# The first batch's x: turned by VectorE behind a trip through DRAM, in place of TensorE's transposes

**Profile.** One profiled execution on the slowest core, in us unless ns is written; L12 is line 12 of the kernel. 1 busy time (PEld: TensorE's weight loads), 2 busy tenths in 40 slices (PEclk: granted clock), 3 DMA queues, 4 the chain that ended last, 5 costly groups with the idle time before them and its releaser, 6 DMA issues.

```text
span 653.1 us, 12899 instructions
## 1 busy us (share of the span) xinstructions
PE 642.6 (98%) x5038; PEld 626.4 (96%) x5038; DVE 412.7 (63%) x629; ACT 234.6 (36%) x493; POOL 144.9 (22%) x136
## 2 busy tenths in 40 slices
PE   7999999999999999999999999999999999999997
PEld 6899999999999999999999999999999999999997
DVE  8959858428667724775752721313976876876876
ACT  3755424214133332322332311212544533443533
POOL 7611422402222521123240353340020000000000
PEclk9999999999999999999999999999999999999999
DMA  6874744514455442364452382210024104100202
GB/s 183 236 207 136 183 118 112 144 38 145 108 136 123 109 118 89 96 146 112 117 151 49 107 322 82 73 49 0 1 73 171 48 1 151 67 1 2 74 0 74
DMA packets 117026, 67.75 MB, mean 104 GB/s; under 512 B 65280, under 2 KB 109824, under 8 KB 116960
## 3 DMA queue, kind: packets, MB, share of 16 engines
q1 hardware_dynamic: 115840, 63.63, 35.2%
q0 software_dynamic: 912, 3.16, 1.6%
q10 hardware_dynamic: 208, 0.10, 0.1%
HBM read 45.23 MB, written 21.63 MB: 102 GB/s over the span
## 4 chain that ended last, share of the span: by engine, by line
PE 94%; DVE 3%; issue 1%; POOL 1%; ACT 0%; DVEq 0%; POOLq 0%; ACTq 0%
PE bank L643 84%; PE bank L661 4%; PE bank L697 3%; PE bank L704 2%; PE bank L682 1%; PE bank L715 1%; DVE inv_p L1190 1%; DVE p_sb L1183 1%; DVE attn L1201 1%; POOL k_raw L586 0%; DVE conv_acc L1476 0%; PE bank L767 0%; DVE h_l L1352 0%; DVE g_sb L1428 0%; DVE g_l L1434 0%
## 5 line engine op out<-in xcount | busy, mean ns | idle before, releaser
L1352 DVE SCALAR_TENSOR_TENSOR h_l<-bank,h_h 128x384 fp32r<-128x384 f32 x96 | 52.6, 550 | 136.6 <-ACT h_h L1058 136.2
L1058 ACT ACTIVATE h_h<-bank 128x384 fp32r<-128x384 f32 x96 | 47.2, 492 | 199.9 <-PE bank L643 199.9
L643 PE MATMUL bank<-h_h,w_ch_h 128*128 128x384 f32 x288 | 98.9, 343 | 0.0
L643 PE MATMUL bank<-h_h,w_ch_l 128*128 128x384 f32 x288 | 96.4, 335 | 0.0
L643 PE MATMUL bank<-u_h,w_ch_l 128*128 128x384 f32 x288 | 96.3, 334 | 0.0
L643 PE MATMUL bank<-u_h,w_ch_h 128*128 128x384 f32 x288 | 96.2, 334 | 0.0
L643 PE MATMUL bank<-u_l,w_ch_h 128*128 128x384 f32 x288 | 96.2, 334 | 0.0
L582 POOL TENSOR_TENSOR q_sc<-q_raw,p_sb 128x512 f32<-128x512 f32 x24 | 31.7, 1320 | 158.9 <-DVE p_sb L1183 158.9
L643 PE MATMUL bank<-h_l,w_ch_h 128*128 128x384 f32 x288 | 65.6, 335 | 0.1
L1476 DVE SCALAR_TENSOR_TENSOR conv_acc<-h_sb,conv_sb,conv_acc 128x768 f32<-128x768 f32 x62 | 63.8, 1029 | 2.2
L643 PE MATMUL bank<-w_out_h,g_h 128*128 128x384 f32 x192 | 64.2, 335 | 0.1
(11 more groups left out here) (131 smaller groups left out, 1178.5 us busy)
## 6 DMA issues: line engine op xcount, KB each, us to landing
q_raw<-in_q_t SPq DMA_DIRECT2D x48, 96.0 KB, 2.8
k_raw<-in_k_t SPq DMA_DIRECT2D x48, 96.0 KB, 2.9
v_nat<-in_v_rows SPq DMA_DIRECT2D x24, 192.0 KB, 3.0
stage<-in_moe_w_ch SPq DMA_DIRECT2D x6, 768.0 KB, 4.8
z_scratch_h<-stage SPq DMA_DIRECT2D x24, 192.0 KB, 2.0
z_scratch_l<-z_out SPq DMA_DIRECT2D x24, 192.0 KB, 2.0
z_h<-z_scratch_h SPq DMA_DIRECT2D x4, 1152.0 KB, 6.1
z_l<-z_scratch_l SPq DMA_DIRECT2D x4, 1152.0 KB, 9.1
```

Source lines behind the costliest of these rows:

```text
L643: mm = pe.matmul(dst, stationary(a), moving(c), start=start and n == 0, stop=stop and n == len(parts_) - 1, **kw)
L1058: act.activation(h2_hl[0][n % 2][:, :], mix[3 + n % 2][:, 0:HALF], ACT.Relu).then_inc(h2_hi, 1)
L1352: dve.scalar_tensor_tensor(h2_hl[1][n % 2][:, :], mix[3 + n % 2][:, 0:HALF], 0.0, h2_hl[0][n % 2][:, :].bitcast(F32), ALU.max, ALU.subtrac ...
```

**Timings so far.**

| what | value |
|---|---|
| median of 3 runs | 657.08 us |
| the profiled execution | 655.31 us, span 653.1 us |
| TensorE matmuls busy | 642.6 us, 98% |
| VectorE busy | 412.7 us, 63% |
| ScalarE busy | 234.6 us, 36% |
| GpSimd busy | 144.9 us, 22% |
| mean DMA rate | 104 GB/s |
| chain that ended last | TensorE 94%, VectorE 3% |

**Computes.**

```python
# q, k, v, f_logit: (4, 8, 768, 48); x: (4, 768, 384)
f = 1.0 / (1.0 + np.exp(-f_logit))
for t in range(S):
    state = f[:, :, t, :, None] * state + np.einsum('bhd,bhe->bhde', k[:, :, t], v[:, :, t])
    y[:, :, t] = np.einsum('bhd,bhde->bhe', q[:, :, t], state)
x = y.transpose(0, 2, 1, 3).reshape(B, S, H * D)

# mixer: w_tok1 (768, 256), w_tok2 (256, 768), w_ch1 (384, 1536), w_ch2 (1536, 384)
h = np.maximum(x.transpose(0, 2, 1) @ w_tok1, 0.0) @ w_tok2
u = x + h.transpose(0, 2, 1)
x = u + np.maximum(u @ w_ch1, 0.0) @ w_ch2

# gated layer: w_in (384, 1024), conv_w (3, 1024), w_out (1024, 384)
h = np.maximum(x @ w_in, 0.0)
conv_out = sum(conv_w[k] * hp[:, k:k + S, :] for k in range(3))   # hp: h with a zero row at each end
out = (h / (1.0 + np.exp(-conv_out))) @ w_out
```

**Patch.** Batch 0 now takes the way of the other batches. SyncE stores and loads x among the loads of weights and of batch 1. VectorE turns three chunks between `judge_p` and `judge_y`, a fourth ahead of the flag (`TURNED_SOON`), and two behind the rests of the hidden layer; then it adds. The transposes on TensorE go, and the first token product's banks no longer hold x. GpSimd makes the rest of weight piece 2. The stores of x have a semaphore per chunk. The recurrence is adapted to the new layout.

```diff
@@ SyncE
             def x_load(b, c):
                 wait(sp, x_lo, NCH * b + c + 1)
-                wait(sp, x_stored, 16 * (NCH * (b - 1) + c + 1))
+                wait(sp, x_stored[c], 16 * (b + 1))
...
             values_load(0, 4)
+            x_store(0, 0)
             weight_load(0)
             values_load(0, 5)
+            x_store(0, 1)
+            x_load(0, 0)
             weight_load(1)
+            x_store(0, 2)
+            x_load(0, 1)
             for load in (f_load, k_load, q_load):
                 load(1, 0)
+            x_load(0, 2)
+            x_store(0, 3)
+            x_load(0, 3)
             weight_load(2)
+            x_store(0, 4)
+            x_store(0, 5)
+            x_load(0, 4)
+            x_load(0, 5)
+            weight_load(3)
             values_load(1, 0)
-            weight_load(3)
             chunk_loads(1, 1)
@@ GpSimd
                 low_of_x(0, c)
+            pool.wait_ge(even_hi, 2)
+            pool.tensor_tensor(PIECES[2][2], stage_view(2, 0), PIECES[2][1].bitcast(F32), ALU.subtract).then_inc(even_lo, 1)
@@ TensorE
-                for i in range(0 if is_first(b) else 2, NU):
+                for i in range(2, NU):
...
-                    if i == 5 and is_first(b):
-                        wait(pe, u_lo, 1)
-                    elif i == 5:
-                        wait(pe, u_sum, NU * (b - 1) + 1)
-                    for c in range(HCH if is_first(b) else 0):
-                        pe.matmul(mix[TOK2_BANK[i]][:, c * P:(c + 1) * P], x_full[:, half * HCH + c, d * P:(d + 1) * P],
-                                  ident[:, :], start=c == 0, stop=False, is_transpose=True, skip_group_check=True)
+                    if i == 5:
+                        wait(pe, u_sum, NU * b + 1)
@@ VectorE
             def turn_x(b, c):
-                wait(dve, x_cut[c], 16 * NBL * b)
+                wait(dve, x_cut[c], 16 * NBL * (b + 1))
                 dve.transpose(x_full[:, c, :], x_full[:, c, :]).then_inc(x_turned, 1)
...
                 if is_first(b):
-                    rest_of_weights(2)
+                    for c in range(TURNED_SOON, NCH):
+                        turn_x(b, c)
+                wait(dve, x_turned, NCH * (b + 1))
+                for i in range(NU):
+                    half, d = divmod(i, KD)
+                    x = turned_x(half, d)
+                    wait(dve, u_ps, NU * b + i + 1)
+                    dve.tensor_tensor(x, by_chunk(mix[TOK2_BANK[i]][:, 0:HALF]), x, ALU.add).then_inc(u_sum, 1)
+                    if 0 < i < 4:
+                        low_of_u(b, i - 1)
+                for d in range(KD):
+                    low_of_u(b, KD + d)
                 if is_first(b):
-                    for i in range(NU):
-                        low_of_u(b, i)
                     rest_of_weights(3)
...
             slot(0, "judge_p", 0)
+            for c in range(TURNED_SOON - 1):
+                turn_x(0, c)
             slot(0, "judge_y", 0)
             rest_of_weights(1)
+            turn_x(0, TURNED_SOON - 1)
             slot(0, "flag", 0)
```

**Forecast.** TensorE, busy 98% of the span, sets the end, so the first channel product's start counts: 58 - 50 + 1 to 2 gives 9 to 10 us lost, the 2.0 us of transposes already taken off; 667 us, range 661 to 674.

**Outcome.** The kernel now needs 2.4% more time.

| | before | after |
|---|---|---|
| median | 655.73 us (655.01 to 900.35, 5 runs) | 671.41 us (669.88 to 672.24, 5 runs) |
| the profiled execution | 655.31 us, span 653.1 us | 672.24 us, span 670.4 us |
| TensorE matmuls busy | 642.6 us, 98% | 646.9 us, 96% |

The ratio is 1.0236, with a 95% interval from 1.0224 to 1.0249: slower by about 15.5 us. (One execution of the kernel before, at 900 us, is left out of the ratio.) The profiled execution of the changed kernel is the slowest of its five, so in the profiles the two spans differ by 17.3 us, more than the medians do.

A forecast was written before the change was run, and what follows sets the result against it.

The forecast's parts named there:

- the trip of x through DRAM in SyncE's one queue: Batch 0's start: x's stores and loads all issue from SyncE; channel products begin at about 58 us, not about 50.
- The steps between the two: Before the first channel product: the last turn (0.54 us), then four sums and three rests at 0.55 us each.
- nothing behind gives it back: After the first channel product: TensorE is full, so none of the delay is recovered.
- the time of the last turn: VectorE's last turn of batch 0's x: chunk 5's loads end near 52 us and land at about 54.
- 2.58 us of queue per chunk: SyncE's queue: one chunk's four loads hold it for 2.58 us, so six hold it for 15.5 us.
- 2.6 us for every landing of a store: SyncE's queue: waits for stores to land take about 2.6 us each, met at chunk 3 and again at chunk 4.
- a possible 2 us for loads behind such a piece: Loads of x queued behind a 768 KB weight piece could add 2 us more.
- The turns ahead of the verdict and the flag: Chunk 2's and 3's turns on VectorE delay the second token product to about 47 us; TensorE idles some 3 + 3 us.
- The fourth piece's rest: On VectorE, the fourth weight piece's rest comes behind the rests of u, costing about 1 us more; summed as 1 to 2.
- GpSimd's rest of the third piece: The third weight piece's rest, moved to GpSimd, costs nothing because GpSimd is idle there.
- The strongest way to the other side: If x's loads issue and land much faster, with the last turn done by 47 us, the time is 655 us.
- the 2.0 us of transposes: On TensorE in batch 0: six groups of three transposes go, 6 x 0.33 = 2.0 us saved.

**Why the direction was right and the size too small.**

The prediction was slower, 667 us in a range from 661 to 674, and the kernel took 671.4. The forecast loss was 10 us on a kernel then taken at 657.1; measured were 15.5 us. The prediction held a loss of under 2% the likeliest (0.71, against 0.28 for more), and it was 2.4%.

**The main cause, as forecast, is the trip of x through DRAM in SyncE's one queue.** With the trip left out and all of VectorE's and GpSimd's new work kept, the ratio to the kernel before falls from 1.0236 to 1.0019, that is by 14.2 of the 15.5 us. The last chunk's loads come last: the last turn on VectorE starts at 60.9 us, and the first channel product, which started at 49.9 us before, waits until 65.2 us. The steps between the two took what had been reckoned: 4.3 us for the turn, four sums and three rests. Behind them TensorE is full, so the loss stays to the end. That step of the prediction held, and so did "nothing behind gives it back": the lag is 17.4 us at the first scores of batch 1 and 17.3 us over the span.

**The term that was mis-sized is the time of the last turn.** The prediction added up about 54 us for the last load's landing; it was 60.9. Two parts make up the 7 us (all times here are of the profiled execution, which is the slowest of five):

- It took 2.58 us of queue per chunk and short issues for all else. Up to 42.6 us the queue fell some 4.6 us behind that sum, for the most part by four items: the first chunk's four loads took 3.61 us, a weight issue 0.90 in place of 0.38, a store 1.37 in place of 0.35, and batch 1's six loads 4.2 us where 3 had been reckoned. Why these issues were longer is open. The transfer engines were busy for 0.79 of this stretch, but also for 0.78 of it (25.4 to 42.6 us) in the kernel before, where two weight issues took 0.38 and 0.39 us; and the second chunk's loads took 2.65 us while the share was 0.98.
- It took 2.6 us for every landing of a store. The stores of chunks 4 and 5 stand behind the 768 KB of the third weight piece and took 5.16 us to land. The prediction named a possible 2 us for loads behind such a piece and left it out of the 667; for the stores it allowed nothing. With only these two stores put ahead of the piece the kernel took 667.0 us, 4.4 us less (3.6 by the ratios to before), and the loads, then behind the piece, landed no later (2.30 us against 2.67).

**The issues are long because the pieces are short.** With the same four transfers a chunk but rows of 1,536 bytes in place of 128-byte pieces, a chunk held the queue for 1.7 us and the kernel took 664.6 us. With one such transfer a chunk it was 0.32 us, and the kernel took 661.6. Some 5 us were then left against the run without the trip. In the profiles, 2.8 of them are there by the first channel product, with stores that landed in 3.6 to 7.8 us on the chain, and 1.8 come behind it, where ScalarE waited for the fourth weight piece: it was issued at 47.0 us and took 7.86 us to land.

**The turns ahead of the verdict and the flag, to which the prediction gave 3 + 3 us of TensorE's idle time, cost nothing of their own.** With all six turns put behind the hidden layer, the kernel took 671.5 us: TensorE's waits of 3.7, 1.7 and 4.1 us became one of 9.9 us before the same first sum. The prediction did not add these 6 us to its sum, so this was no error of size, but the idle time was a symptom.

**The fourth piece's rest costs what was forecast.** From the first channel product to batch 1's first scores it took 9.9 us before. It took 11.5 us in four variants of the changed kernel: without the trip, with the last stores put ahead of the weight piece, with four loads of whole rows per chunk, and with all turns behind the hidden layer. The 1.6 us are VectorE's: the fourth piece's rest now stands behind the sums and rests of u, and the scans of batch 1 behind that. The forecast was 1 to 2.

**The clock was not forecast, and costs little here.** TensorE stood idle from 41.3 to 45.1 us and from 58.1 to 62.2 us, and each time the granted clock fell from 2.4 to 1.2 GHz. This table of stretches of the changed kernel has, from the left: stretch; length; busy time (instructions) of TensorE, weight loads, VectorE, ScalarE and GpSimd; granted clock; DMA share; GB/s.

```profile
41.00:45.20 4.20, 0.46 (x4) 0.10 (x3) 0.81 (x3) 0.00 (x0) 0.00 (x0) 0.79 0.48 109
45.20:50.00 4.80, 4.80 (x17) 4.79 (x16) 2.10 (x4) 0.00 (x0) 0.00 (x0) 0.50 0.45 66
...
57.90:62.10 4.20, 0.16 (x1) 0.00 (x0) 1.71 (x4) 0.00 (x0) 0.15 (x1) 0.81 0.59 133
...
65.20:70.60 5.40, 5.38 (x17) 5.40 (x18) 4.89 (x8) 3.32 (x7) 0.00 (x0) 0.50 0.85 224
```

Seventeen channel matmuls ran 0.32 us apart in place of 0.17, which is 2.5 us of TensorE's time. But from the first channel product to the scores the changed kernel took 12.1 us, only 0.6 more than the four variants at 11.5, because VectorE's scans would have held TensorE there anyway. Two of the four, with the last stores first and with the turns behind the hidden layer, also ran their first nine and eight channel matmuls at half clock, and took 11.47 and 11.46 us like the other two. So about 0.6 us of the loss are the clock's. The slow matmuls of the first token product, from 45.2 to 50.2 us, cost nothing, since the last loads of x came later anyway. With 36 small matmuls put ahead of the wait for the first sum, the clock stayed full and this stretch took 10.8 us, but it began 1.8 us later and the time was 672.6 us. The 0.6 us are read from the traces; a run in which the clock alone was held up, with nothing else moved, was not made.

**That GpSimd's rest of the third piece is free held in this kernel, but by luck of the timing.** It ran from 54.5 to 58.1 us, while VectorE stood waiting for x. In the run without the trip it met VectorE's work: it ran from 44.6 to 48.1 us, and a rest of u that starts at 46.4 took 2.09 us in place of 0.55, while two sums that started at 45.3 took their usual 0.5 each. The Trainium skill, "SBUF — State Buffer", section "Who interferes with whom", says that GpSimd and VectorE share a pair of ports under an exclusive lock, and that a VectorE operation with both inputs in SBUF contends with a GpSimd one that reads SBUF. By that rule, the trace agrees: the rest of u reads both inputs from SBUF and ended 0.4 us behind GpSimd, and the sums read one input from PSUM and were not held.

**The strongest way to the other side did not come.** It needed the last turn by 47 us; it came at 60.9. Even with no trip at all the kernel was not faster than before: the 2.0 us of transposes were eaten by the blocked rest of u (1.5 us), by the 1.6 us behind the first channel product, and by a gap of 1.07 us at 33.4 us on TensorE for which the trace shows no releaser and which no run here explains.

**What to carry to other kernels.**

A trip through DRAM that is free where another stage hides it is not free at the start, where it is the last thing to wait for (in the kernel before, where the other batches make this trip, none of TensorE's listed waits is for x): 2 us of transposes on the full engine were cheaper than 14 us of trip. Count what one queue has to issue in order, with the issue times of that very kind of transfer (0.62 us with 128-byte pieces, 0.42 with long ones here), and put nothing large ahead of a small store whose landing the queue itself will wait for. When an engine's waits move about as you reorder another engine, look for the one release that does not move: here it was the last chunk's load.

**What the runs showed of the hardware.**

- A landing depended on what stood ahead in the same queue: a 192 KB store landed in 2.15 us with nothing large ahead and in 5.16 us behind a 768 KB load. The Trainium skill, "DMA: Bandwidth & Descriptors", section "Anatomy of one DMA — SWDGE (gpsimd) path", puts a fixed cost of about 2.0 us on a transfer that GpSimd issues, mostly its completion. The shortest landings here, 1.8 us for a transfer of x from SyncE's queue, are of that size, though not issued by GpSimd. That the 5.16 us are queueing on top of it is read from the change of order.
- TensorE's granted clock fell to half in idle stretches of 3.7 and 4.1 us, and stayed down after work had begun again: from 45.1 to about 50.2 us, and from 62.2 to about 70.5 us.
- One float32 matmul of 128 columns, of those put in to keep TensorE busy, is two in the trace and took 0.22 us, not the 0.11 that a row of three transposes in 0.33 us had suggested.
- One issue held SyncE's queue for 0.62 us with 384 pieces of 128 bytes and for 0.42 us with 32 pieces of 1,536 bytes, of the same 48 KB.
